# First half of the attention output stored as six tiles over six rounds, first expert chunk loaded later, a head's first masked product moved behind a pair of scores

**Trace summary.** How to read it: one execution, slowest core, us unless ns; L and a number is a source line. 1 busy time by engine, 2 the same in 40 slices (tenths; PEclk the granted TensorE clock), 3 DMA queues, 4 the chain that set the end, 5 groups by cost and what they waited for, 6 DMA issues and landing times.

```text
span 870.6 us, 13204 instructions
## 1 busy us (share of the span) xinstructions
PE 823.5 (95%) x5441; PEld 748.6 (86%) x5441; DVE 424.3 (49%) x690; ACT 288.9 (33%) x496; POOL 131.7 (15%) x125
## 2 busy tenths in 40 slices
PE   5799999999999999849999999999999999999996
PEld 4589998999989989749999999978888888888885
DVE  5746676776656763258555555544313111131111
ACT  3123323333323343445555555533213111121111
POOL 6001121211111210023333331000001000010001
PEclk9999999999979999859999999999999999999998
DMA  5212222222241101286767677640001000010001
GB/s 135 55 41 60 60 54 70 61 52 60 59 162 41 34 5 56 78 260 188 221 210 216 216 217 216 196 140 7 0 1 49 1 0 1 1 49 0 1 1 48
DMA packets 57471, 72.36 MB, mean 83 GB/s; under 512 B 17696, under 2 KB 40064, under 8 KB 57280
## 3 DMA queue, kind: packets, MB, share of 16 engines
q1 hardware_dynamic: 54624, 63.89, 24.9%
q0 software_dynamic: 2784, 7.58, 2.9%
HBM read 57.24 MB, written 6.30 MB: 73 GB/s over the span
## 4 chain that ended last, share of the span: by engine, by line
PE 90%; DVE 5%; DMA 2%; issue 2%; POOL 1%; ACT 0%; SPq 0%; POOLq 0%; ACTq 0%; DVEq 0%
PE bank L1287 14%; PE bank L1492 8%; PE bank L1494 8%; PE bank L1493 7%; PE pair L1245 5%; PE pair L1451 3%; PE pair L1453 3%; PE pair L1452 3%; PE first_pair L1271 3%; PE bank L1222 3%; PE first_pair L1273 3%; PE bank L1218 2%; PE first_pair L1512 2%; PE first_pair L1510 2%; PE first_pair L1511 2%; PE bank L1512 2%
## 5 line engine op out<-in xcount | busy, mean ns | idle before, releaser
L1287 PE MATMUL bank<-v_sb,prob 128*128 128x66 f32 x1152 | 145.7, 278 | 0.0
L1287 PEld LDWEIGHTS bank<-v_sb,prob 128*128 128x128 f32 x1152 | 144.6, 198 | 0.1
L891 DVE TENSOR_REDUCE neg_max<-pair 128x1 f32<-128x768 f32 x93 | 88.7, 954 | 73.6 <-PE pair L1245 73.5
L1177 DVE TENSOR_TENSOR g_sb<-bank,a_sb 128x512 f32<-128x512 f32 x36 | 24.9, 692 | 187.3 <-PE bank L1494 187.3
L1492 PE MATMUL bank<-x_hi,wt 128*128 128x512 f32 x288 | 112.1, 389 | 1.6 <-DVE x_lo L1158 1.6
L1494 PE MATMUL bank<-x_hi,wt 128*128 128x512 f32 x288 | 112.0, 389 | 0.0
L1493 PE MATMUL bank<-x_lo,wt 128*128 128x512 f32 x288 | 112.0, 389 | 0.0
L651 ACT ACTIVATE prob<-first_pair 128x384 f32<-128x384 f32 x128 | 59.6, 489 | 137.2 <-PE first_pair L1273 136.3
L958 DVE TENSOR_TENSOR wt<-w_raw,wt 128x2048 fp32r<-128x2048 f32 x41 | 93.6, 2287 | 15.7 <-ACT wt L686 15.7
L686 ACT ACTIVATE wt<-w_raw 128x2048 fp32r<-128x2048 f32 x41 | 78.3, 1909 | 1.7 <-DMA w_raw<-in_moe_w_dram 1.1
L1451 PE MATMUL pair<-ht_hi,wt 128*128 128x240 f32 x256 | 71.3, 279 | 0.0
(11 more groups left out here) (229 smaller groups left out, 1625.1 us busy)
## 6 DMA issues: line engine op xcount, KB each, us to landing
w_raw<-in_moe_w_dram SPq DMA_DIRECT2D x32, 1024.0 KB, 9.0
q_raw<-in_q_dram SPq DMA_DIRECT2D x16, 192.0 KB, 2.4
k_raw<-in_k_dram SPq DMA_DIRECT2D x16, 192.0 KB, 2.5
v_sb<-in_v_dram SPq DMA_DIRECT2D x16, 192.0 KB, 3.0
qb<-qa SPq DMA_DIRECT2D x16, 192.0 KB, 2.6
kc<-kd SPq DMA_DIRECT2D x16, 192.0 KB, 2.6
w_raw<-in_moe_w_a_dram SPq DMA_DIRECT2D x3, 1024.0 KB, 7.1
w_raw<-in_moe_w_b_dram SPq DMA_DIRECT2D x3, 1024.0 KB, 8.7
```

Source lines behind the costliest of these rows:

```text
L891: dve.tensor_reduce(neg_max[n % 2][:, t:t + 1], masked_in(n, t)[:, :, 0:HALF], AX.XY, ALU.max, negate=True).then_inc(mx_done, 1)
L1287: last = pe.matmul(o_tiles[:, t, :], prob[s][:, j, t * P:(t + 1) * P], v_in_sb[u][:, j, :], start=(j == 0 and t == 0), stop=(j == NT - 1), ...
```

**Starting point.**

| what | value |
|---|---|
| median of 3 executions | 874.21 us |
| the three | 904.11, 868.36, 874.21 us |
| the profiled execution | 872.69 us, span 870.6 us, granted clock 0.976 |
| TensorE matmul busy | 823.5 us, 95% |
| VectorE, ScalarE, GpSimd busy | 424.3, 288.9, 131.7 us |

**Task.**

```python
mask = q_assign[:, :, :, None] == k_assign[:, :, None, :]        # B 2, H 8, S 768, D 64, 16 clusters
scores = np.where(mask, scale * np.matmul(q, k.transpose(0, 1, 3, 2)), -1e9)
attn = np.exp(scores - np.max(scores, axis=-1, keepdims=True))
attn = attn / (np.sum(attn, axis=-1, keepdims=True) + 1e-09)
attn_out = np.matmul(attn, v)
x = attn_out.transpose(0, 2, 1, 3).reshape(B * S, H * D)         # 1536 x 512
# routed experts: E 8, F 1024
for e in range(E):
    m = expert_idx == e                                          # argmax of the token's logits
    out[m] = gate_w[m, None] * (np.maximum(x[m] @ w1[e], 0.0) @ w2[e])
# then (x @ w_a) * (x @ w_b) @ w_out, width 1536
```

**Modification.** The store of the first half of x, one transfer of 1.5 MB at the end of round 9, becomes six transfers of 256 KB, one at the end of each of the rounds 9 to 14. The load of the first 1 MB weight chunk, which followed that store in round 9, is issued at the end of round 13's turn of SyncE. The gather waits for 8 stores rather than 3. In TensorE's stream of a round the first masked product of head r+2 comes after the fourth pair of scores of head r rather than before it.

```diff
+            def store_tile(t):
+                sp.dma_start(x_rows[0:S, :].rearrange("(p t) d -> p t d", t=NT)[:, t, :],
+                             x_tok[:, t, :]).then_inc(x_stored, 16)
...
-                if r == H + 1:
+                if H + 1 <= r <= H + NT:
                     sp.wait_ge(x_done, H)
-                    store_rows(0, 0, DM)
+                    store_tile(r - H - 1)
+                if r == HEADS - 3:
                     load_expert(0, 0, 0, (0,))
...
-            pool.wait_ge(x_stored, 48)
+            pool.wait_ge(x_stored, 16 * (NT + 2))
...
                 for n in made(r): unit0(n, 0)
+                scores_t(r, 3)
                 for n in masked(r): masked_scores(n, 0)
-                scores_t(r, 3)
                 for n in made(r): unit0(n, 1)
```

**Effect.** Run time went down by 0.74%.

The kernel after the change takes 863.17 us (median of 13 executions), the kernel before 868.64 us (13 executions). The ratio is 0.9926, with a 95% interval of 0.9898 to 0.9953: 6.4 us faster, between 4.1 and 8.9 us. Executions more than 1.5% above the fastest of their kernel are left out of every ratio, here three of after and two of before, while the medians count all of them.

What follows compares the result with a forecast made beforehand. TensorE was taken as the bound, only its pauses and clock giving time back. 2.0 + 5.0 = 7.0 us, plus 0.9, made 7.9 us off 872.7: 864.8, stated as 866 us; 878 us if the load lands late, neither way over 2%.

Steps and rivals of the forecast that it cites:

- no change beyond 2%: Whole kernel: a fall over 2% needs 17 us, which no row offers; such a rise needs several new clock falls.
- the two terms of the forecast: Round 9: TensorE's 2.04 us idleness before the first masked product, and 5.0 us lost to half clock for 10.4 us after.
- Cause taken away by the schedule: Round 9: smaller store, load gone and operand asked for later mean no pause and no clock fall, 7.0 us gained.
- The moved product: Masked product a pair of scores later: also hides the other operand wait, 0.9 us between 120 and 145 us.
- I count nothing for it: Order of TensorE's products in the rounds: otherwise stays loose enough for VectorE's maxima, credited with no gain.
- The way to the other side: Round 14: load landing 3 to 4 us late pauses TensorE about 2 us, costs 7 us; with small waits, 878 us.

**Why the prediction was right, and what its sum left out.**

The forecast was 866 us, a gain of 7.9 us summed up and no change beyond 2%; measured were 863.17 us and a gain of 6.4 us (4.1 to 8.9). The absolute figure is partly luck: 7.9 us were taken from one execution of 872.7 us and the 864.8 us left were rounded up to 866 without a reason. The median of before turned out to be 868.64 us, and 7.9 us less than that is 860.7 us.

The main cause of the gain is the one forecast. In the kernel before, 1.5 MB of store and 1 MB of weights issued together in round 9 held up a small operand transfer behind them by 2.7 us (4.8 us from issue to landing, against a median of 2.1 us). TensorE stood idle for 2.04 us in the next round and ran the following 10.4 us at a granted clock of 0.52. That round took 25.27 us in one profile and 23.64 us in a second one; after the change it took 18.56 and 18.60 us. So the two terms of the forecast, 2.0 us of pause and 5.0 us of slow clock, came to 6.7 and 5.0 us together. That the slow clock came from the pause is supported by the traces of six pauses, those of 1.86 us and more having it behind them and the shorter ones not.

- **Cause taken away by the schedule.** The forecast held the smaller store and the missing load responsible. With the load alone moved away there was no pause and the round took 18.60 us (ratio 0.9939); with the store alone split, none either (18.58 us, ratio 0.9914). Either was enough to take the pause away. The forecast didn't say so and counted one gain, which was right.
- **The moved product.** The forecast credited it with hiding a 0.9 us wait in another round. That wait isn't at a fixed place: traces of the old order show single such waits of 0.55 to 1.27 us in changing rounds, or none, and those of the new order at most 0.4 us. But the product's move does more than that. Alone, with store and load left where they were, it made the kernel 0.993 of before (0.990 to 0.996): TensorE is ready for the product 0.7 us later, the pause was 1.54 us, and behind it the clock stayed full. With one more store of 256 KB behind the load the pause was 1.86 us, the slow clock was back and the timed gain was gone (1.0001), though the trace puts only 3.2 us of it in that round. With the product moved in that round alone the pause was 1.18 us and the clock full, and yet the kernel took 1.0005 of before (0.9970 to 1.0039): its trace has 2.7 us of small losses in three other rounds and the long start of the old order. The Trainium skill (page "TensorE: Matmul & The Clock Gate", Part 1, "The HAM clock gate") says that the array's clock is gated to half by how busy TensorE has been; the traces agree in that half clock followed idle time here, with 1.86 us enough and 1.54 us not in six traces.
- **The start, not foreseen.** In round 0 (head 0's) the move takes out a pause of 0.50 us for a row maximum, in a stretch that both kernels begin at half clock, and the clock rises sooner. From head 0's to head 1's transfer of row maxima two traces of before take 28.45 and 28.51 us, two of after 25.74 and 27.31 us. With the old order put back in round 0 alone it was 28.51 us again. Over all traces it is 28.45 to 28.51 us in six of seven with the old order and 25.41 to 27.31 us in all seven with the new one. The forecast had "I count nothing for it" for the rest of the order; that term was missing from the sum.
- **Why the sum isn't larger.** The first pair of traces differs by 12.5 us, of which 1.6 us lie before any changed instruction. Taking two traces of each kernel and the time up to head 14's transfer, before is at 310.64 and 307.18 us, after at 298.70 and 303.00 us: 8.1 us on average, of which 6.3 us are from head 1 to head 14, 2.0 us are the start, and nothing is left (-0.2 us) ahead of it. From that transfer to the end all four take 559.4 to 560.0 us. That 8.1 us comes so near the 7.9 us summed up is partly luck: the rounds gave 1.6 us less than forecast and the start, counted as nothing, gave 2.0 us. The timed gain of 6.4 us contains 8.1 us in its interval. What the start gains on average is open: putting the old order back there did not show in the time (0.9929 against 0.9926, with some 3 us of uncertainty either way), and one trace of the old order had a start of 20.57 us because its clock happened to rise by 46 us. Against the 25.7 us of after, the old order loses 2.8 us in most traces and wins 5.2 us in that one.
- **The way to the other side.** The forecast feared the late load, which ScalarE wants ahead of round 14. It landed 1.7 us early. With the 1.5 MB store put in one piece ahead of it in round 13, it landed 1.28 us too late for ScalarE, and TensorE still didn't pause: the kernel took 0.9917 of before. The slack is there, about 3.8 us in all.

**What to carry to other kernels.**

A pause of TensorE in an otherwise busy stretch can cost several times its length through the clock, here 5.0 and 6.7 us for 1.92 and 2.04 us: look at the granted clock in the window behind each wait, not at the wait alone. Before splitting or moving several transfers, ask what stands ahead of the delayed one and how much of it must go; here 1.0 MB of 2.5 was enough to remove the pause, and one moved product left a pause short enough for the clock to stay full. When the effect is below one per cent, profile both kernels twice before taking the difference of two traces for the gain: here one pair gave 12.5 us for a measured 6.4 us. A change in the rounds can also be worth something in the start, where the clock happens to be low: count it, or say that it isn't counted.

**What the runs showed of the hardware.**

- Granted clock behind a pause: full after 1.18, 1.27 and 1.54 us, lost after 1.86, 1.92, 2.04 and 2.65 us. The loss behind the pause was 3.2, 3.1, 4.6 and 1.6 us, in that order, so it doesn't grow with the pause.
- The time at which the clock rises at the start differs from execution to execution: with the same instructions up to there, the old order had matmuls at full-clock length by 46 us in one trace and still at half-clock length at 62 to 64 us in six. In the new order they were at full-clock length by 62 us in five and still at half at about 63 us in two.
- A small transfer issued 8.4 us after the last of 2.5 MB took 4.6 to 5.0 us to land in four traces (median 2.1 us); behind 2.75 and 3.0 MB it took 5.3 and 6.1 us. Each time three input loads of 192 KB stood between them, as they do after the change. The Trainium skill (page "DMA: Bandwidth & Descriptors", "Queues, rings and completion order") says that what SyncE issues shares one row of rings; the traces agree in that an unrelated transfer of the same issuer paid for the large ones. Whether it would have been spared if another engine had issued it wasn't tested, so the delay may lie in that row or in the DMA engines, which were about 90% busy in the 2.5 us after its issue in the kernel before.
- A load of 1 MB landed 5.4 us after its issue behind a 256 KB store, and 8.4 us behind one of 1.5 MB.
